# Order of an attention visit, six more dummy products, and sums kept in PSUM

### Which function is being tuned?

```python
scores = scale * np.matmul(q, k.transpose(0, 1, 3, 2)) + bias      # bias: slope times distance
scores = np.where(keep, scores, -1e9)                              # keep: 8 global keys, the last 96
a = np.exp(scores - scores.max(-1, keepdims=True))
x = (a / (a.sum(-1, keepdims=True) + 1e-9)) @ v
...
logits = x @ w_gate                                                # first mixture
P = np.exp(logits - logits.max())
for _ in range(8):
    P /= P.sum(1, keepdims=True) + 1e-9
    P /= P.sum(0, keepdims=True) + 1e-9
    P *= N / E
for e in range(8):
    out += P[:, e:e+1] * (np.maximum(x @ w1[e], 0) @ w2[e])
...
p = domain_probs / (domain_probs.sum(-1, keepdims=True) + 1e-9)    # second mixture, on out
for e in range(4):
    out2 += p[:, e:e+1] * (np.maximum(out @ w1b[e], 0) @ w2b[e])
```

### What was edited?

Four edits. In a visit PE now does the scores of u+2, the turn of u, and last the values of u-1; the first of these visits is preceded by the values of one lead unit, as before. In a visit DVE normalises u+1 before the bias of u+2; ACT's x_high of the unit before now stands ahead of the exponentials. The dummy products go from 8 to 11 at the start, and 3 more stand after the first two units' scores. The sums c11 and c21 are written over the PSUM chains that they are made from, not to `work` in SBUF, so Relu and rest read PSUM, and the waits for those chains go by `hh_done` in place of `added`. The lead is unchanged.

```diff
-    WARM_UPS = 8
+    WARM_UPS, MORE_WARM_UPS = 11, 3
...
+        def keep_warm(pe, times):
+            for i in range(times):
+                pe.matmul(h_ps[0][:, 0:P], ones[:, :], ones[:, :], start=True, stop=True)
...
-                def run(eng):
-                    finish(eng, u - 1)
-                    if u < ALL_UNITS:
-                        begin(eng, u)
...
+                def run(pe):
+                    if u == FIRST_STEP:
+                        weigh_values(pe, LEAD_UNITS)
+                    if u < ALL_UNITS:
+                        begin_tensor(pe, u)
+                    weigh_values(pe, u - 1)
...
+                def run(act):
+                    if u + 3 in split_units:
+                        round_queries(act, u + 3)
+                    if u < ALL_UNITS:
+                        copy_turned(act, u)
+                    finish_scalar(act, u - 1)
+                    if u + 2 < ALL_UNITS:
+                        exponentials(act, u + 2)
...
+                def run(dve):
+                    if u + 1 < ALL_UNITS:
+                        normalise(dve, u + 1)
+                    if u + 3 in split_units:
+                        rest_of_queries(dve, u + 3)
+                    if u + 2 < ALL_UNITS:
+                        bias_and_max(dve, u + 2)
+                    finish_vector(dve, u - 1)
...
-        s1, u2_first, u4, c11, c22, c21 = (work[:, i, :] for i in range(6))
+        s1, u2_first, u4, c22 = (work[:, i, :] for i in (0, 1, 2, 4))
+        c11, c21 = chain_b, chain_c
...
-            at_least(pe, added, 6 * (q - 1) + (1 if g == 0 else 3))
+            at_least(pe, hh_done, 8 * (q - 1) + (1 if g == 0 else 4))
...
-            at_least(pe, added, 6 * (q - 1) + (5 if g == 0 else 6))
+            at_least(pe, hh_done, 8 * (q - 1) + (6 if g == 0 else 8))
...
-                    pe.wait_ge(added, 6 * q + 6)
+                    pe.wait_ge(hh_done, 8 * q + 8)
...
-            dve.tensor_tensor(c11, chain_b[g], s1, ALU.add).then_inc(added, 1)
+            dve.tensor_tensor(c11[g], chain_b[g], s1, ALU.add).then_inc(added, 1)
...
-            if g == 1:
-
-                dve.wait_ge(hh_done, 8 * q + 6)
-            dve.tensor_tensor(c21, chain_c[g], u2[g], ALU.add).then_inc(added, 1)
+            dve.tensor_tensor(c21[g], chain_c[g], u2[g], ALU.add).then_inc(added, 1)
...
             for i in range(WARM_UPS):
-                pe.matmul(y_ps[0][:, 0:P], ones[:, :], ones[:, :], start=True, stop=True)
+            keep_warm(pe, WARM_UPS)
             for u in range(2):
                 scores(pe, u)
+            keep_warm(pe, MORE_WARM_UPS)
```

More of the change, by code:

```diff
@@ L693, in lead, with slots_of, attention_tensor, attention_scalar @@
                     between(eng, u)
-        def attention_slots(begin, finish):
+        FIRST_STEP = LEAD_UNITS + 2
+        def slots_of(step):
+            return {u - FIRST_STEP: [step(u)] for u in range(FIRST_STEP, ALL_UNITS + 1)}
+        def attention_tensor():
             def step(u):
-                def run(eng):
-                    finish(eng, u - 1)
+                def run(pe):
+                    if u == FIRST_STEP:
+                        weigh_values(pe, LEAD_UNITS)
                     if u < ALL_UNITS:
-                        begin(eng, u)
-                return run
[L704 to L707, removed]
+                        begin_tensor(pe, u)
+                    weigh_values(pe, u - 1)
+                return run
+            return slots_of(step)
+        def attention_scalar():
+            def step(u):
+                def run(act):
[6 more added lines that the diff above has]
+                        exponentials(act, u + 2)
+                return run
+            return slots_of(step)
+        def attention_vector():
+            def step(u):
+                def run(dve):
[6 more added lines that the diff above has]
+                    finish_vector(dve, u - 1)
+                return run
+            return slots_of(step)
         S = TILES * P
@@ L1538, in turn_tensor @@
             if k < 2:
-                pe.wait_ge(added, 6 * q + (1 if k == 0 else 3))
+                pe.wait_ge(hh_done, 8 * q + (1 if k == 0 else 4))
             else:
@@ L1596, in relu_c11 @@
             act.wait_ge(added, 6 * q + (1 if g == 0 else 3))
-            act.activation(quarter(hh_hi, g, 0, 0), c11, ACT.Relu).then_inc(hh_hi_done, 1)
+            act.activation(quarter(hh_hi, g, 0, 0), c11[g], ACT.Relu).then_inc(hh_hi_done, 1)
         def relu_c22(act, q, g):
@@ L1604, in relu_c21 @@
             act.wait_ge(added, 6 * q + (5 if g == 0 else 6))
-            act.activation(quarter(hh_hi, g, 0, 1), c21, ACT.Relu).then_inc(hh_hi_done, 1)
+            act.activation(quarter(hh_hi, g, 0, 1), c21[g], ACT.Relu).then_inc(hh_hi_done, 1)
         def relu_c12(act, q, g):
@@ L1703, in pass_vector @@
                 add_c11(dve, ph, q, 0, new)
-                rest_of_quarter(dve, q, 1, 0, 0, 0, c11)
+                rest_of_quarter(dve, q, 1, 0, 0, 0, c11[0])
                 add_c22(dve, q, 0)
@@ L1708, in pass_vector @@
                 add_c11(dve, ph, q, 1, new)
-                rest_of_quarter(dve, q, 4, 1, 0, 0, c11)
+                rest_of_quarter(dve, q, 4, 1, 0, 0, c11[1])
                 if more:
@@ L1715, in pass_vector @@
                 rest_of_quarter(dve, q, 5, 1, 1, 1, c22)
-                rest_of_quarter(dve, q, 6, 0, 0, 1, c21)
+                rest_of_quarter(dve, q, 6, 0, 0, 1, c21[0])
                 rest_of_quarter(dve, q, 7, 1, 1, 0, chain_a[1])
@@ L1722, in pass_vector @@
                 add_output(dve, ph, p, hf, 0, begins)
-                rest_of_quarter(dve, q, 8, 1, 0, 1, c21)
+                rest_of_quarter(dve, q, 8, 1, 0, 1, c21[1])
                 turns, ahead = begins and ph in (1, 2), ends and ph + 1 < len(PHASES)
@@ L1868, in _ @@
             pe.wait_ge(ones_done, 1)
-            for i in range(WARM_UPS):
-                pe.matmul(y_ps[0][:, 0:P], ones[:, :], ones[:, :], start=True, stop=True)
+            keep_warm(pe, WARM_UPS)
             for u in range(2):
                 scores(pe, u)
+            keep_warm(pe, MORE_WARM_UPS)
             pe.wait_ge(ident_done, 1)
@@ L1877, in _ @@
                 lead(pe, begin_tensor, weigh_values)
-                expert_tensor(pe, 0, together(attention_slots(begin_tensor, weigh_values), gate_tensor(True)))
+                expert_tensor(pe, 0, together(attention_tensor(), gate_tensor(True)))
             with pe.Else():
@@ L1893, in _ @@
                 lead(act, begin_scalar, finish_scalar, first_expert_scalar)
-                expert_scalar(act, 0, together(attention_slots(begin_scalar, finish_scalar), gate_scalar(),
+                expert_scalar(act, 0, together(attention_scalar(), gate_scalar(),
                                                first_half_scalar()))
@@ L1912, in _ @@
                 lead(dve, begin_vector, finish_vector, other_masks)
-                expert_vector(dve, 0, keep_output, together(attention_slots(begin_vector, finish_vector), mix_slot,
+                expert_vector(dve, 0, keep_output, together(attention_vector(), mix_slot,
                                                             gate_vector(), first_half_vector(True)))
```

### What does the profiler show before the change?

One profiled execution on the slowest core, in us unless ns is written; L12 is line 12 of the kernel. 1 busy time (PEld: TensorE's weight loads), 2 busy tenths in 40 slices (PEclk: granted clock), 3 DMA queues, 4 the chain that ended last, 5 costly groups with the idle time before them and its releaser, 6 DMA issues.

```text
span 1632.6 us, 24995 instructions
## 1 busy us (share of the span) xinstructions
PE 1618.8 (99%) x8423; PEld 1437.6 (88%) x8423; DVE 1043.3 (64%) x1721; ACT 670.8 (41%) x1369; POOL 719.9 (44%) x490
## 2 busy tenths in 40 slices
PE   9999999999999999999999999999999999999999
PEld 6877778998998898899899899899889988989988
DVE  6676577566566566876556656678655668565663
ACT  4565423343344344344334334434434434433432
POOL 3554104445345345444544534544444454453451
PEclk9999999999999999999999999999999999999999
DMA  4543301221221221212122122122121213212211
GB/s 134 162 142 115 105 1 53 78 79 51 77 77 51 77 77 52 78 53 78 56 73 77 51 77 77 51 77 78 52 77 53 77 53 113 81 53 77 77 52 39
DMA packets 71376, 121.01 MB, mean 74 GB/s; under 512 B 5952, under 2 KB 18816, under 8 KB 71296
## 3 DMA queue, kind: packets, MB, share of 16 engines
q1 hardware_dynamic: 70720, 117.89, 21.7%
q10 hardware_dynamic: 576, 2.10, 0.4%
HBM read 116.83 MB, written 3.15 MB: 73 GB/s over the span
## 4 chain that ended last, share of the span: by engine, by line
PE 91%; DVE 6%; issue 1%; ACT 1%; DMA 0%; POOL 0%; DVEq 0%; SPq 0%; ACTq 0%
PE y_ps L922 10%; PE y_ps L921 10%; PE y_ps L920 10%; PE h_ps L920 10%; PE h_ps L922 10%; PE h_ps L921 10%; PE x_ps L922 4%; PE x_ps L920 4%; PE x_ps L921 4%; PE pt_ps L922 2%; PE s_ps L922 2%; PE s_ps L920 2%; PE pt_ps L921 2%; PE pt_ps L920 2%; PE s_ps L921 2%; PE x_ps L673 1%
## 5 line engine op out<-in xcount | busy, mean ns | idle before, releaser
L1322 POOL TENSOR_TENSOR w_lo<-stage,w_hi 128x1024 fp32r<-128x1024 f32 x88 | 222.9, 2553 | 385.9 <-ACT w_hi L1317 385.9
L1303 POOL TENSOR_TENSOR w_ops<-stage,w_ops 128x512 fp32r<-128x512 f32 x176 | 231.3, 1325 | 339.8 <-ACT w_ops L1298 339.8
L1675 DVE SCALAR_TENSOR_TENSOR hh_lo<-work,hh_hi 128x384 fp32r<-128x384 f32 x264 | 265.1, 1009 | 95.3 <-ACT hh_hi L1597 54.7
L922 PE MATMUL y_ps<-w_hi,hh_lo 128*128 128x512 f32 x704 | 274.9, 390 | 0.0
L921 PE MATMUL y_ps<-w_lo,hh_hi 128*128 128x512 f32 x704 | 274.7, 390 | 0.0
L920 PE MATMUL y_ps<-w_hi,hh_hi 128*128 128x512 f32 x704 | 274.6, 390 | 0.0
L1569 ACT ACTIVATE work<-h_ps 128x384 f32<-128x384 f32 x88 | 43.3, 492 | 459.5 <-PE h_ps L922 459.5
L920 PE MATMUL h_ps<-x_sums,w_ops 128*128 128x384 f32 x528 | 176.7, 335 | 1.5 <-ACT work L1575 1.5
L921 PE MATMUL h_ps<-x_sums,w_ops 128*128 128x384 f32 x528 | 176.6, 335 | 0.0
L922 PE MATMUL h_ps<-x_sums,w_ops 128*128 128x384 f32 x528 | 176.5, 334 | 0.0
L922 PEld LDWEIGHTS y_ps<-w_hi,hh_lo 128*128 128x128 f32 x704 | 132.1, 188 | 27.7
(11 more groups left out here) (234 smaller groups left out, 3620.7 us busy)
## 6 DMA issues: line engine op xcount, KB each, us to landing
stage<-moe_w SPq DMA_DIRECT2D x88, 1024.0 KB, 5.0
k_raw<-k_twice SPq DMA_DIRECT2D x28, 256.0 KB, 2.9
v_sb<-v_windows SPq DMA_DIRECT2D x20, 256.0 KB, 3.3
q_raw<-q_twice SPq DMA_DIRECT2D x28, 128.0 KB, 3.1
result<-acc SPq DMA_DIRECT2D x12, 256.0 KB, 2.0
stage<-moe_w ACTq DMA_DIRECT2D x4, 512.0 KB, 5.5
stage<-moe_w SPq DMA_DIRECT2D x4, 512.0 KB, 6.0
k_sb<-k_windows SPq DMA_DIRECT2D x6, 256.0 KB, 2.7
```

Source lines behind the costliest of these rows:

```text
L922: return pe.matmul(dst, w_lo, m_hi, start=False, stop=last, skip_group_check=adds_on)
L1303: pool.tensor_tensor(w1_op(i, 1), RAW_OPS[i], w1_op(i, 0).bitcast(F32), ALU.subtract).then_inc(ops_done, 1)
L1322: pool.tensor_tensor(lo, raw, hi.bitcast(F32), ALU.subtract).then_inc(w2_done, 1)
L1675: dve.scalar_tensor_tensor(quarter(hh_lo, g, f, side), source, 0.0, quarter(hh_hi, g, f, side).bitcast(F32), ALU.max, ALU.subtract).then_i ...
```

### How fast was the old version?

| what | value |
|---|---|
| median of 3 runs | 1635.84 us (1634.96 to 1635.96) |
| the profiled execution's own time | 1634.46 us |
| its span | 1632.6 us |
| PE busy | 1618.8 us (99%) |
| PEld busy | 1437.6 us (88%) |
| DVE busy | 1043.3 us (64%) |
| ACT busy | 670.8 us (41%) |
| POOL busy | 719.9 us (44%) |
| chain that ended last | PE 91%, DVE 6%, issue 1%, ACT 1% |
| granted PE clock, mean | 1.0 |

### Faster or slower?

The kernel needs nearly the same time, 0.39% more.

Over 21 runs of each, the changed kernel takes 1641.23 us (1635.8 to 1646.25) and the kernel before 1634.97 us (1632.25 to 1637.58). The ratio is 1.0039, interval 1.0028 to 1.0049: slower by about 6 us. The 21 times of the changed kernel form two groups: ten from 1635.80 to 1637.95 us with a mean granted clock of 0.999 or 1.0, eleven from 1641.23 to 1646.25 us with 0.991 to 0.995. The execution that was profiled (1645.59 us, span 1643.8) is of the second group.

The account below looks back on a forecast made before the run. The prediction took TensorE to bound the kernel nearly everywhere. It summed 1635.8 - 8 (switches and normalising in the visits) - 5 (the clock, weighed in part) = 1623 us, range 1614 to 1631, with 0.89 for faster.

Parts of the forecast that it names:

- Normalising before the bias: Attention visits: takes normalisation out of the loop from turn to next scores, removing 2.3 us of PE waits and perhaps another 1.
- One switch between fp32 and fp32r each way: Some 28 visits with split scores: PE's new order leaves it out, saving 0.15 to 0.2 us each, 4 to 6 us.
- A lift of the clock near 10 us: Lead: 14 dummies interleaved with scores raise PE's clock, two chances in three; about 7 us back between 12 and 36 us.
- The present dummies: Start of the kernel: the existing dummies last 3.78 us and did not raise PE's clock from 1.2 GHz.
- Keeping the sums c11 and c21 in PSUM: Loops of the later experts: takes work only from engines with time to spare, so 0 us.
- the one rival with a price, 1637 us: Clock stays low, dummies delay first scores, values behind the turn wait for copies: 1637 us; slower overall was given 0.03.
- time to spare: Later experts' loops: TensorE busy 200.00 of 200 us, while DVE works 117.23 and ACT 77.06.

### Why was the prediction wrong?

The prediction was 1623 us, 1614 to 1631, with 0.89 for faster; measured were 1641.23 us, slower by 6.3 us. The main cause is VectorE's new order in a visit. With VectorE's old order put back in the changed kernel, and nothing else, the time is 1628.40 us; between executions whose clock held that edit is worth 1637.01 - 1628.21 = 8.8 us, and in the traces, from unit 10's turn to unit 47's, 162.30 - 153.69 = 8.6 us. With the new order alone in the kernel before, the time goes from 1632.90 to 1647.60 us.

- **Normalising before the bias was to take that work out of the loop from turn to the next scores, for about 3 us won. This step failed, and it is the one that turned the sign.** The loop it named exists: the 2.3 us of PE waits for it went away, and seven visits of the first block of tokens took 1.2 us less. But the move closed another loop, which the prediction never traced: bias (VectorE), exponentials and then the rounded hidden layer, h_hi (ScalarE, in program order), its rest, h_lo, and normalise (VectorE), and the next bias. Before, the normalisation ran while ScalarE did the exponentials; now VectorE idles 1.43 us in a visit of the second block. The eight visits there went from 28.12 to 34.28 us, and with VectorE's old order put back to 27.74. Eight visits of the third block went from 35.57 to 41.75, and back to 38.83. The row to ask for was VectorE's idle time by releaser in one visit, with ScalarE's program order beside it: VectorE had only 0.24 and 0.32 us of idle time in a visit of 3.40 us, so any work that could no longer overlap there had to lengthen it.
- **The same step had no term for whom the moved work meets.** VectorE's rest of the queries takes 0.42 us in 27 of 28 visits before. After, it often begins while GpSimd makes the rest of the keys, and takes up to 1.49 us. On the new loop of the third block that is, by estimate, some 4.3 of its 6.2 us.
- **One switch between fp32 and fp32r each way was to be left out, for 4 to 6 us. This step failed.** The time was lost at another place instead of saved. From the last expert product to the first after the visit, in the kernel before: 0.32, 0.59, 0.58, 0.35 us to values (119.16 to 119.48), scores (120.07), turn (120.65), products (121.00), 1.84 us in all. After: 0.22, 0.48, 0.52, 0.59 us to scores (130.41 to 130.63), turn (131.11), then, by the visit ahead of it, from turn to values (126.67 to 127.19) and to products (127.78), 1.81 us. Values that follow a turn start 0.52 us after it where the products started 0.35 us after it; that takes back what the scores won. Visits bound by PE are 4.44 us after and 4.45 before. With PE's and ScalarE's new order alone, the same stretch from turn 10 to 47 took 3.0 us more, because scores at the head of the visit wait for the normalisation; the kernel took 1635.69 us against 1635.48, ratio 1.0012.
- **A lift of the clock near 10 us was given two chances in three and about 7 us. The mechanism was right, its hold was mis-sized.** With the dummies alone the time is about 1626.7 us where the clock held (4 of 12 executions) and 1636.0 where it fell back: 9 us apart, and 6.2 us under the 1632.90 of the kernel before, in a third of the executions. In the profile of the changed kernel it rose before 7 us and was down again by 14 (the granted clock is 0.65 from 10 to 20 us and 0.50 from 20 to 40). The prediction had no case for a rise that does not last.
- **The present dummies were said not to raise it. That was true of the trace it was read from, not of others.** With the old eight dummies and PE's and ScalarE's new order, the eight score products at 5.63 us take 1.25 us, where they take 2.29 in the kernel before; the level was lost again by 13.57. With VectorE's new order alone, values at 15.43 us take 0.80 us, the fast level. Part of the gain is thus already in the time before, whose runs spread from 1631.2 to 1636.8 us on one chip.
- **Keeping the sums c11 and c21 in PSUM was put at 0 us. Nearly right.** From the first to the last product of the loops that reads x_hi, the three kernels with the sums in PSUM take 1343.2 to 1343.5 us, the four without 1344.8 to 1345.4: 1.3 to 2.2 us won. PE's four waits for a kept part, 1.5 us in all, are gone.
- **The range.** It was added from gains whose signs were taken as safe; the one rival with a price, 1637 us, was that values wait for copies, the dummies delay the first scores and the clock stays low. The real way to the other side was a wait between VectorE and ScalarE, the two engines that the prediction said have time to spare; they are 64% and 41% busy over the span.

Not settled: what decides in one execution whether the raised clock holds. Executions with the same dummies and PE waits of nearly the same length in the first 13 us (0.76, 0.90 and 1.34 us where it held, 0.70, 0.91 and 1.33 where it fell) went either way.

### What carries over to other kernels?

Before work is moved earlier on an in-order engine, write down for one visit what the other engines do during that work: an overlap that is lost can cost more than a removed dependency gains, and no busy share of the span shows it. Write down too which other engine's operations the moved work now meets: the rest of the queries met GpSimd's and grew from 0.42 to as much as 1.49 us. After a reorder, a wait's name is the last link of a loop, not its cause; move that link alone and see if the wait only changes its name, as the 10.1 us wait for the queries became an 11.2 us wait for the normalisation. When the clock at the start differs from run to run, read one trace per group of times, and compare executions of the same group.

### What did the runs show of the hardware?

PE can be fully busy at half clock for a long time: in the changed kernel it is busy 20.00 of 20 us from 20 to 40 us at a granted clock of 0.50, the level of 1.2 GHz. What it runs there are values on 16 rows (8 products in 1.32 us), turns and scores. In the kernel before, the same stretch shows 1.00 in the clock column, the third number from the end, while four score products at 32.37 take 2.08 us:

```profile
20.00:40.00 20.00, 20.00 (x96) 12.42 (x95) 12.23 (x58) 9.97 (x37) 10.29 (x7) 1.00 0.34 87
```

So durations tell the level more safely than that column. The mean clock of a run misleads in the same way: of 24 runs of the kernel before on one chip, five of the six that read 1.0 took 1635.2 to 1636.8 us, and 17 of the 18 that read 0.992 to 0.998 took 1631.2 to 1634.5.

The Trainium skill, page "TensorE: Matmul & The Clock Gate", Part 1, says that the half clock is the default and that activity releases it. The trace agrees as to the rise, after dummies and scores (from 2.29 to 1.23 us for eight score products); it also shows PE at the low level while it is busy for 20.00 of 20 us.

VectorE's rest of the queries, an operation on two SBUF tensors, takes 0.42 us alone. With PE's and ScalarE's new order alone it takes 1.48 us when it begins at 146.28 us, just after GpSimd's k_lo has begun at 146.19 for 1.28 us. The same is seen in the loops: the rest of a quarter of the hidden layer, from 300 to 1600 us, first before with its source in SBUF (busy time and mean, then the least, median and greatest duration), then after with it in PSUM.

```profile
L1675 DVE SCALAR_TENSOR_TENSOR hh_lo<-work,hh_hi 128x384 fp32r<-128x384 f32 x250 | 252.6, 1015 | 89.4 <-ACT hh_hi L1597 51.6 <-ACT hh_hi L1601 34.8
```

```profile
L1675 DVE SCALAR_TENSOR_TENSOR hh_lo<-work,hh_hi x250: 548/559/2095, 299.9 to 1586.9; 128x384 fp32r<-128x384 f32 x125
```

```profile
L1712 DVE SCALAR_TENSOR_TENSOR hh_lo<-s_ps,hh_hi 128x384 fp32r<-128x384 f32 x84 | 46.8, 558 | 49.4 <-ACT hh_hi L1637 49.4
```

The mean of 1015 ns is made of two kinds. Before, the 126 that begin while GpSimd has nothing running take 551 to 559 ns, as long as those that read PSUM. The 124 that begin while GpSimd is at work take 1479 ns in the mean, and 122 of them end 0.41 to 0.53 us after the GpSimd operation that they met. So the place in PSUM saves a wait and not work: all rests together fall from 298.4 to 188.2 us in this window, more than the 99 us by which VectorE became less busy over the span. The 84 that still read SBUF after have a mean of 574 ns, since the 39 that meet GpSimd begin when at most 0.24 us of its operation is left.

The Trainium skill, page "SBUF — State Buffer", section "SBUF: two separate sides", says that a VectorE instruction with two SBUF inputs and a GpSimd instruction that reads SBUF exclude each other for a whole instruction. The ends 0.41 to 0.53 us after GpSimd's agree with it.
